# A two-layer feed-forward kernel: half-height products run as 64-row tiles, pairs ordered in groups of 3, 3 and 2

### What is the reference?

```python
def _attn_ref(x, weight):                 # x (4, 4096, 192), weight (8, 7)
    w = softmax(weight)                   # over the 7 taps, per head
    ...
    out = np.einsum('hk,bskhg->bshg', w, x_unf)     # x_unf: 7 shifted copies of x
    ...
def _moe_ref(x, w_in, w_out):             # (16384, 192), (192, 2048), (2048, 192)
    h = x @ w_in
    g = h * np.cos(h)
    return (g @ w_out).astype(np.float32)

def _moe2_ref(x, w_in, w_out):
    h = x @ w_in
    g = np.where(h > 0.0, h, alpha * (np.exp(np.minimum(h, 0.0)) - 1.0))
    return (g @ w_out).astype(np.float32)
```

### What was edited?

- The product with `in_b_lo` uses only the high part of x, on 64 partitions: half 0 of a pair reads partitions 0 to 63 (`xb`), half 1 partitions 64 to 127 (a new buffer, `xb_hi2`). The product of the two low parts, which the 128-row form included, is dropped.
- The pairs of a tile form groups (0,1,2), (3,4,5), (6,7). In a group the first pair runs its eight 128-row products, then the 64-row products of all pairs of the group follow one another, then the 128-row products of the other pairs.
- PE alternates between first products of a group and second products of the group before it; ACT and DVE follow by group.
- `phase` (3 buffers) and `g` (2) become one ring `work` of 5, in which rounding, reduction, function and `g` are in place; `g_hi` and `g_lo` have 3 buffers instead of 4. `mixed` has two buffers.

```diff
-LEAD = 4
-G_BUFS = 4
+G_BUFS = 3
+RING = 5
 SLOTS = 3
+GROUPS = ((0, 1, 2), (3, 4, 5), (6, 7))
...
-        phase = sb("phase", [P, SLOTS, 1024])
-        g = sb("g", [P, 2, 1024])
+        xb_hi2 = sb("xb_hi2", [P, 2, TOK], F32R)
+        work = sb("work", [P, RING, 1024])
...
                 if "b" in terms:
-                    mm = pe.matmul(dst, lhsT=layer.in_b_hi[:, f], rhs=xb[:, b, :], start=False, stop=False)
-                    mm = pe.matmul(dst, lhsT=layer.in_b_lo[:, f], rhs=xb[:, b, :], start=False, stop=True)
+                    mm = pe.matmul(dst, lhsT=layer.in_b_hi[:, f], rhs=xb[:, b, :], start=False, stop=stop)
             return mm
...
+        def half_rows(pe, n, start=False, stop=False):
+
+            layer, r, b = layers[n // PAIRS1], n % PAIRS, n // PAIRS % 2
+            for half, src in enumerate((xb, xb_hi2)):
+                rows = slice(half * DB, (half + 1) * DB)
+                f = slice((2 * r + half) * P, (2 * r + half + 1) * P)
+                dst = slots[n % SLOTS][:, half * TOK:(half + 1) * TOK]
+                mm = pe.matmul(dst, lhsT=layer.in_b_lo[rows, f], rhs=src[rows, b, :], start=start, stop=stop)
+            return mm
...
+        def first_products(pe, tile, pairs):
+            n = tile * PAIRS + pairs[0]
+            others = [tile * PAIRS + r for r in pairs[1:]]
+            wait_slot(pe, n)
+            if pairs[0] == 0:
+                l, t = tile // TILES, tile % TILES
                 pe.wait_ge(x_hi[l], 2 * (t + 1))
                 pe.wait_ge(xa_lo_ready[l], t + 1)
                 pe.wait_ge(xb_lo_ready[l], t + 1)
+            full_rows(pe, n, ("hi", "lo", "b"), start=True)
+            wait_slot(pe, others[-1])
+            half_rows(pe, n, stop=True).then_inc(h_ready, 1)
+            for m in others:
+                half_rows(pe, m, start=True)
+            for m in others:
+                full_rows(pe, m, ("hi", "lo", "b"), stop=True).then_inc(h_ready, 1)
...
+            for tile in range(2 * TILES):
+                if tile == TILES:
+                    pe.wait_ge(w_lo, 2 * PIECES)
+                if tile > 0:
+                    first_products(pe, tile, GROUPS[0])
+                    for r in GROUPS[2]:
+                        second_product(pe, (tile - 1) * PAIRS + r)
+                else:
                     pe.wait_ge(w_lo, PIECES - 1)
+                first_products(pe, tile, GROUPS[1])
+                for r in GROUPS[0]:
+                    second_product(pe, tile * PAIRS + r)
+                first_products(pe, tile, GROUPS[2])
+                if tile == 0:
                     pe.wait_ge(w_lo, PIECES)
+                for r in GROUPS[1]:
+                    second_product(pe, tile * PAIRS + r)
+            for r in GROUPS[2]:
+                second_product(pe, (2 * TILES - 1) * PAIRS + r)
...
+                a, b = (t * PAIRS + r for r in GROUPS[2])
+                reduce_turns(dve, a)
+                reduce_turns(dve, b)
+                times_cosine(dve, a)
+                times_cosine(dve, b)
+                if t < TILES - 1:
                     lo_part_b1(dve, t + 1)
```

More of the change, by code:

```diff
@@ L164, in mixed_ffn_kernel @@
         PIECE_TILE = TILES - 1 - PIECES
+        LO_BEFORE_ROUND = (2, 3, 1, 4, 5)
         def stage_view(m):
@@ L204, in wait_out_stored, with full_rows @@
             eng.wait_ge(out_stored[t % BATCH], 16 * STORES * (t // BATCH + 1))
-        def first_part(pe, n, terms):
+        def full_rows(pe, n, terms, start=False, stop=False):
             layer, r, b = layers[n // PAIRS1], n % PAIRS, n // PAIRS % 2
@@ L213, in first_part @@
                 if "hi" in terms:
-                    mm = pe.matmul(dst, lhsT=layer.in_a_hi[:, f], rhs=xa_hi[:, b, :], start=True, stop=False)
+                    mm = pe.matmul(dst, lhsT=layer.in_a_hi[:, f], rhs=xa_hi[:, b, :], start=start, stop=False)
                     mm = pe.matmul(dst, lhsT=layer.in_a_lo[:, f], rhs=xa_hi[:, b, :], start=False, stop=False)
@@ L272, in tensor_program @@
             pe.wait_ge(w_lo, 1)
-            first_part(pe, 0, ("hi",))
-            first_part(pe, 1, ("hi",))
+            full_rows(pe, 0, ("hi",), start=True)
+            full_rows(pe, 1, ("hi",), start=True)
             pe.wait_ge(xa_lo_ready[0], 1)
-            first_part(pe, 0, ("lo",))
+            full_rows(pe, 0, ("lo",))
             pe.wait_ge(x_hi[0], 2)
@@ L279, in tensor_program @@
             pe.wait_ge(w_lo, FIRST_PIECES)
[L280 to L285, removed]
-                    pe.wait_ge(w_lo, PIECES - 1)
-                if n == PAIRS // 2:
-                    pe.wait_ge(w_lo, PIECES)
[L289 to L293, removed]
+            full_rows(pe, 0, ("b",))
+            half_rows(pe, 0, stop=True).then_inc(h_ready, 1)
+            half_rows(pe, 1)
+            half_rows(pe, 2, start=True)
+            full_rows(pe, 1, ("lo", "b"), stop=True).then_inc(h_ready, 1)
+            full_rows(pe, 2, ("hi", "lo", "b"), stop=True).then_inc(h_ready, 1)
+            for tile in range(2 * TILES):
[6 more added lines that the diff above has]
+                else:
+                    pe.wait_ge(w_lo, PIECES - 1)
+                first_products(pe, tile, GROUPS[1])
[3 more added lines that the diff above has]
+                if tile == 0:
+                    pe.wait_ge(w_lo, PIECES)
+                for r in GROUPS[1]:
+                    second_product(pe, tile * PAIRS + r)
+            for r in GROUPS[2]:
+                second_product(pe, (2 * TILES - 1) * PAIRS + r)
         def hi_parts1(act, t):
@@ L301, in hi_parts1 @@
                 act.wait_ge(h_ready, PAIRS * (t - 1))
-            act.activation(xa_hi[:, b, :], mixed[:, 0, :], ACT.Copy).then_inc(x_hi[0], 1)
+            act.activation(xa_hi[:, b, :], mixed[:, b, 0:TOK], ACT.Copy).then_inc(x_hi[0], 1)
             act.wait_ge(mix_step, MIX * (t + 1))
-            act.activation(xb[0:DB, b, 0:HALF], mixed[0:DB, 1, 0:HALF], ACT.Copy)
-            act.activation(xb[DB:P, b, HALF:TOK], mixed[DB:P, 1, 0:HALF], ACT.Copy)
-            act.activation(xb[0:DB, b, HALF:TOK], mixed[DB:P, 1, 0:HALF], ACT.Copy).then_inc(x_hi[0], 1)
+            src = mixed[:, b, TOK:TOK + HALF]
+            act.activation(xb[0:DB, b, 0:HALF], src[0:DB], ACT.Copy)
+            act.activation(xb_hi2[DB:P, b, HALF:TOK], src[DB:P], ACT.Copy)
+            act.activation(xb[0:DB, b, HALF:TOK], src[DB:P], ACT.Copy)
+            act.activation(xb_hi2[DB:P, b, 0:HALF], src[0:DB], ACT.Copy).then_inc(x_hi[0], 1)
         def hi_parts2(act, t):
@@ L333, in round_turns @@
         def round_turns(act, n):
-            if n == 1:
-                act.wait_ge(w_lo, 3)
+            if n < RING:
+                act.wait_ge(w_lo, LO_BEFORE_ROUND[n])
+            else:
+                act.wait_ge(g_lo_ready, n - RING + 1)
             act.wait_ge(h_ready, n + 1)
-            act.activation(phase[:, n % SLOTS, :].bitcast(I32), slots[n % SLOTS][:],
+            act.activation(work[:, n % RING, :].bitcast(I32), slots[n % SLOTS][:],
                            ACT.Identity, bias=QUARTER).then_inc(rounded, 1)
@@ L341, in cosine @@
             act.wait_ge(reduced, n + 1)
-            s = n % SLOTS
-            act.activation(phase[:, s, :], phase[:, s, :], ACT.Sin, scale=-TWO_PI).then_inc(func1, 1)
+            buf = work[:, n % RING, :]
+            act.activation(buf, buf, ACT.Sin, scale=-TWO_PI).then_inc(func1, 1)
         def g_hi_on_act(act, n):
@@ L347, in g_hi_on_act @@
             wait_freed(act, n)
[L348 removed]
+            act.activation(g_hi[:, n % G_BUFS, :], work[:, n % RING, :], ACT.Copy).then_inc(g_hi1, 1)
         def exponential(act, n):
[L351 removed]
+            buf = work[:, n % RING, :]
+            act.wait_ge(g_lo_ready, n - RING + 1)
             act.wait_ge(h_ready, n + 1)
[L353 removed]
+            act.activation(buf, slots[n % SLOTS][:], ACT.Relu, scale=-1.0).then_inc(negative, 1)
             act.wait_ge(negative, n - PAIRS1 + 1)
[L355 removed]
+            act.activation(buf, buf, ACT.Exp, scale=-1.0).then_inc(func2, 1)
         def scalar_program(act):
@@ L366, in scalar_program @@
             hi_parts1(act, 0)
[L367 to L384, removed]
-                    take_output1(act, TILES - 1)
[L386 to L389, removed]
+            for t in range(TILES):
+                a, b, c = (t * PAIRS + r for r in GROUPS[0])
+                round_turns(act, a)
+                if t == 0:
+                    hi_of_weights(act, EARLY_PIECES)
+                round_turns(act, b)
+                cosine(act, a)
+                round_turns(act, c)
+                if t == 0:
+                    hi_of_weights(act, EARLY_PIECES + 1)
+                cosine(act, b)
+                cosine(act, c)
+                if t > 0:
+                    take_output1(act, t - 1)
+                g_hi_on_act(act, a)
+                g_hi_on_act(act, b)
+                g_hi_on_act(act, c)
+                if t == 0:
```

(165 more changed lines are left out.)

52 lines of the change are left out of this document (20 added, 32 removed).

### Where does the old version spend its time?

One profiled execution on the slowest core, in us unless ns is written; L12 is line 12 of the kernel. 1 busy time (PEld: TensorE's weight loads), 2 busy tenths in 40 slices (PEclk: granted clock), 3 DMA queues, 4 the chain that ended last, 5 costly groups with the idle time before them and its releaser, 6 DMA issues.

```text
span 2358.0 us, 27200 instructions
## 1 busy us (share of the span) xinstructions
PE 2326.6 (99%) x10240; PEld 1924.9 (82%) x10240; DVE 1562.5 (66%) x1787; ACT 1467.5 (62%) x1620; POOL 1332.0 (56%) x588
## 2 busy tenths in 40 slices
PE   5999999999999999999999999999999999999998
PEld 4888888888888888888888888888888888888887
DVE  7777777777777777877655555555555555555554
ACT  5777777777777777777755545555555455555553
POOL 2555555555555555655565555555555555555554
PEclk9999999999999999999999999999999999999999
DMA  4101011011010111210111111111011111110100
GB/s 90 32 18 33 17 33 33 17 33 32 18 33 17 33 33 26 51 41 29 54 36 41 27 34 41 25 36 40 22 41 27 34 41 25 36 41 21 40 14 14
DMA packets 245557, 77.23 MB, mean 33 GB/s; under 512 B 219824, under 2 KB 223920, under 8 KB 245424
## 3 DMA queue, kind: packets, MB, share of 16 engines
q1 hardware_dynamic: 243760, 75.27, 13.5%
q10 hardware_dynamic: 1664, 0.21, 0.1%
HBM read 46.07 MB, written 29.36 MB: 32 GB/s over the span
## 4 chain that ended last, share of the span: by engine, by line
PE 98%; DVE 1%; DMA 0%; issue 0%; ACT 0%; SPq 0%; ACTq 0%
PE acc_a L244 30%; PE acc_b L250 20%; PE slot L214 10%; PE slot L215 10%; PE slot L217 10%; PE slot L219 10%; PE slot L220 10%; DVE mixed L409 0%; DMA all_taps<-in_weight 0%; DMA stage<-in_moe_w_out 0%; DVE in_a_lo L440 0%; DVE phase L446 0%; DVE mixed L406 0%; DVE in_b_lo L440 0%; DVE g L459 0%
## 5 line engine op out<-in xcount | busy, mean ns | idle before, releaser
L591 POOL TENSOR_TENSOR g_lo<-g,g_hi 128x1024 fp32r<-128x1024 f32 x512 | 1249.9, 2441 | 1003.2 <-DVE g_hi L471 477.2
L353 ACT ACTIVATE phase<-slot 128x1024 f32<-128x1024 f32 x256 | 263.4, 1029 | 548.1 <-PE slot L220 548.1
L465 DVE SCALAR_TENSOR_TENSOR g<-phase,slot 128x1024 f32<-128x1024 f32 x256 | 312.6, 1221 | 318.3 <-ACT phase L355 316.4
L446 DVE SCALAR_TENSOR_TENSOR phase<-phase,slot 128x1024 f32<-128x1024 int32 x256 | 312.6, 1221 | 255.5 <-ACT phase L337 255.4
L343 ACT ACTIVATE phase<-phase 128x1024 f32<-128x1024 f32 x256 | 272.1, 1063 | 249.0 <-DVE phase L446 248.2
L214 PE MATMUL slot<-xa_hi,in_a_hi 128*128 128x512 f32 x1024 | 400.2, 391 | 25.0 <-DVE in_a_lo L440 18.2
L215 PE MATMUL slot<-xa_hi,in_a_lo 128*128 128x512 f32 x1024 | 399.8, 390 | 0.0
L219 PE MATMUL slot<-xb,in_b_hi 128*128 128x512 f32 x1024 | 399.2, 390 | 0.0
L217 PE MATMUL slot<-xa_lo,in_a_hi 128*128 128x512 f32 x1024 | 399.1, 390 | 0.0
L220 PE MATMUL slot<-xb,in_b_lo 128*128 128x512 f32 x1024 | 399.1, 390 | 0.0
L244 PE MATMUL acc_a<-g_hi,out_a_hi 128*128 128x512 f32 x1024 | 315.2, 389 | 0.0
(11 more groups left out here) (74 smaller groups left out, 2287.3 us busy)
## 6 DMA issues: line engine op xcount, KB each, us to landing
x_raw<-mid SPq DMA_DIRECT2D x64, 256.0 KB, 2.9
mid<-y_a SPq DMA_DIRECT2D x32, 256.0 KB, 2.0
mid<-y_b SPq DMA_DIRECT2D x32, 256.0 KB, 2.4
x_t<-mid SPq DMA_DIRECT2D x64, 128.0 KB, 3.4
out<-out_t SPq DMA_DIRECT2D x128, 64.0 KB, 1.9
x_raw<-in_x SPq DMA_DIRECT2D x112, 68.0 KB, 2.4
x_raw<-in_x SPq DMA_DIRECT2D x118, 36.0 KB, 2.1
out<-out_t SPq DMA_DIRECT2D x128, 32.0 KB, 1.6
```

The costliest lines, as they stand in the source:

```text
L446: dve.scalar_tensor_tensor(phase[:, s, :], phase[:, s, :].bitcast(I32), QUARTER, slots[s][:], ALU.subtract, ALU.subtract).then_inc(reduced, 1)
L465: dve.scalar_tensor_tensor(g[:, n % 2, :], phase[:, s, :], 1.0, slots[s][:], ALU.subtract, ALU.max).then_inc(g_ready, 1)
L591: pool.tensor_tensor(g_lo[:, n % G_BUFS, :], g[:, n % 2, :], g_hi[:, n % G_BUFS, :].bitcast(F32), ALU.subtract).then_inc(g_lo_ready, 1)
```

### How fast was the old version?

| what | value |
|---|---|
| time, median of 3 runs | 2360.34 us (2359.68 to 2362.24) |
| the profiled execution | 2359.75 us, its span 2358.0 us |
| PE busy | 2326.6 us (99%), 10240 products |
| PE weight loads busy | 1924.9 us (82%), 10240 loads |
| DVE / ACT / POOL busy | 1562.5 us (66%) / 1467.5 us (62%) / 1332.0 us (56%) |
| granted PE clock | full in all 40 slices |
| chain that ended last | PE 98%, DVE 1% |

### Faster or slower?

Slower: a run takes 3.2% more time than it did.

The changed kernel takes 2437.48 us (median of 4 runs, 2435.85 to 2437.96) against 2360.99 us before: a ratio of 1.0323, with a 95% interval of 1.0305 to 1.0341. It is slower by 76.5 us, where 68 us less was predicted. The profiled execution took 2437.96 us, its span is 2436.1 us (before: 2358.0 us).

A forecast was written before the change was run, and what follows sets the result against it. The prediction took PE to bound the kernel in both layers and summed 2360 - 116 (starts saved) + 38 (changes of shape) + 10 (tile starts) = 2292 us, with a range of 2242 to 2345 us.

The forecast's parts named there:

- PE bounds both layers, so only its products count: Whole kernel: PE is 98% of the chain that ended last; only fewer or denser products shorten a tile of 160.
- 512 starts of 0.227 us go, minus 116 us: Products with low `in_b` weights: 1024 made half as high, two side by side, saving 512 starts, minus 116 us.
- 384 changes of shape at 0.1 us, at most 0.16 us: 38 us: Three runs of 64-row products a tile: 6 shape changes, estimated 0.1 us each, plus 38 us; bound 63 us.
- The tightest place is the start of a tile: Between groups across tiles: 5.7 us chain against 6.8 us of 30 second products; 0.15 us a tile allowed, 10 us.
- The other engines' averages, 56 to 66% busy, leave room: Engines other than PE: average busy shares of 56 to 66% were taken to leave room for the grouped order.
- The way to slower: Pair weight loads not overlapping, only 39 us saved, shape changes at 0.16 us: 2384 us; chance of slower 0.14.

### Why was the prediction wrong?

The main cause: in layer 1 GpSimd's low part of `g`, 2.4 to 2.6 us long and in the new order up to three in a row, runs at the same time as DVE's operations on two SBUF operands and stops them, and PE waits for DVE. DVE's low part of x took 2.51 us in place of 0.42 us, and PE waited for it 57.9 us at 30 tile starts. With GpSimd's operation cut to a quarter of its columns, which leaves work out, the changed kernel took 2330.6 us, 107 us less than its 2437.5 us; with all work kept and three waits on GpSimd, which pull the two engines apart at two places of a tile and at the weight pieces, it took 2386.7 us, 51 us less.

- *PE bounds both layers, so only its products count.* This held before the change and still holds nearly in layer 2 (36.22 us a tile, 0.45 us above the 35.77 us that PE needs alone). It failed in layer 1; DVE held 27% of the whole chain that ended last, where it had held 1%.
- *512 starts of 0.227 us go, minus 116 us.* The gross gain was right: two 64-row products start 0.01 us apart and the next two 0.23 us later.
- *384 changes of shape at 0.1 us, at most 0.16 us: 38 us.* The term was mis-sized, and its bound was wrong. A group's two changes cost 0.43 us, 0.21 us each, some 82 us in all (192 groups). The bound counted the time until the array is empty; but the next weights are not loaded ahead across a change either (0.35 us without a load). With the 64-row products put back to 128 rows, in the same new order, the kernel took 2467.4 us: the net gain of the tiles is 30 us. With 82 us in place of 38 us, PE alone would have come to 2360 - 116 + 82 = 2326 us, close to the 2330.6 us with GpSimd's short operation: this term alone does not make the kernel slower.
- *The tightest place is the start of a tile: a chain of 5.7 us into the low part of x, beside 6.8 us of PE's products; 0.15 us a tile is allowed, 10 us in all.* The place was right and the price wrong: this is the step that failed. The chain was summed from durations of the old order, among them 0.42 us for the second subtraction of x. In the new order that stood at 2.51 us, held up by GpSimd. In one steady tile the chain from the start of the last first product took 8.4 us, and 6.3 us with the three waits on GpSimd, where PE has 7.0 us of products. In place of 10 us, the difference to the kernel with GpSimd's short operation is 107 us, the start and the tiles with weight pieces included; the steady layer-1 tile went from 36.27 to 37.35 us though PE's own work for it had fallen to 35.77 us.
- *The other engines' averages, 56 to 66% busy, leave room.* An average of two layers hid that DVE was 77% busy in layer 1 before the change (580 of 750 us); after it, 96% (722 of 750 us), held up rather than working more: it runs as many instructions as before.
- *Not in the sum at all:* the start, where tiles 0 and 1 took 24.5 us longer, and the tiles that split layer 2's weights, 33.4 us longer over seven tiles: DVE's low part of a piece took 3.42 us in most of them in place of 1.22 us, PE waited 24.8 us for the low part of x, and after these waits its clock was granted at half, worth some 9 us by an estimate from the distance of its products. With GpSimd's short operation the start took 82.0 us in place of 100.1 us (75.6 us before the change), and these seven tiles 250.4 us in place of 287.3 us.
- *The way to slower* was named in the weight loads of two 64-row tiles that do not overlap; in fact the two start together, in the same hundredth of a microsecond.

The diff also removed GpSimd's waits for the mixing. That by itself is not the cause: the kernel before without these waits took 2360.5 us, with mixing steps as short as ever.

### What carries over to other kernels?

When work is regrouped, check not only each engine's busy share but which operations will now run at the same time: durations from the old order hold only while the neighbours stay the same, above all for DVE operations on two SBUF operands beside GpSimd. Moving one such collision helps only if the operation that collides in its place is off the chain: freeing the low part of x and the weight pieces alone made the kernel 15 us slower, freeing four mixing steps as well made it 51 us faster, both against the changed kernel. Price a change of TensorE's tile shape as two late starts, here 0.43 us for a run of 64-row products. A pair saves 0.227 us, so that by estimate a run breaks even at two pairs and pays from three; no run here changed the length of a run alone.

### What did the hardware show that was not expected?

- DVE operations with one operand in PSUM ran at full speed beside GpSimd (1.21 us, as before), those with both in SBUF did not: a 0.42 us subtraction took 2.51 us, a 1.22 us one 3.42 us. The added time, 2.1 to 2.2 us, is nearly the length of GpSimd's operation, not a share of it. Layer 2's copy of `g`, with one operand, in SBUF, was held up too: 1.13 us on average, 0.69 us beside GpSimd's short operation.
- A change between 128-row and 64-row products costs about 0.21 us, and no weights are loaded ahead across it.
- Here PE's long waits cost time again behind them. During the 13.4 us wait at tile 1 the granted clock fell to 0.50, the lower of its two levels, 1.2 GHz, from 64.2 to 77.9 us, and the products behind the wait followed one another 0.43 us apart instead of 0.227 us. In the tiles with weight pieces the same happened at six waits of 3 to 4 us. The timeline of the changed kernel:

```profile
72.97 0.77 PE L210 MATMUL slot<-xa_hi,in_a_hi 128*128 128x512 f32 x1 [13.35 <-POOL xa_lo L689]
73.54 0.63 PE L211 MATMUL slot<-xa_hi,in_a_lo 128*128 128x512 f32 x1
73.96 0.63 PE L213 MATMUL slot<-xa_lo,in_a_hi 128*128 128x512 f32 x1
```
